# The last expert's output goes to the last layer's first group of tokens on the chip, not through memory

## What was changed

The eighth expert's y no longer goes through memory for the first group. GpSimd gathers that group's rows of the seven other experts (a token of the eighth, or a dropped one, gets a row of zeros) while the eighth computes. `taken` holds, for each of 3 pieces of 96 slots, a matrix of zeros and ones that says which token has which slot; it is made of the tokens' positions by three matmuls and three compares. After the last product y is copied out of its banks, turned by TensorE (`turn_y`), parted in `yh` and `yl`, and added to the turned rows of the others by products with `taken` in the same bank (`add_y`). y is also stored to memory for the other two groups, in one transfer. The second halves of the last layer's weights are loaded as soon as the slots are free, where their low pieces will lie, and parted in place during the first twelve steps (`HIGH_AT`, `LOW_BY_DVE`, `LOW_BY_POOL`). In the first ten steps the in-steps use five banks in turn. The filler matmuls go.

```diff
+        def by_blocks(t):
+
+            return t.rearrange("p (c a r) -> p a c r", c=DC, a=BB)
+
+        def in_order(t):
+
+            return t.rearrange("p (a c r) -> p a c r", c=DC, a=BB)
...
-        H2_FIRST = (0, 1, 2, 6, 0, 1, 2, 7)
+        Y_BANK = (6, 7, 0, 1)
+
+        def rows_of(b):
+
+            return b[0:KP, 0:SB * P].rearrange("m (k d) -> m k d", k=SB)
+
+
+        H2_FIRST = Y_BANK + (2,)
 
         def h2_bank(m):
 
-            return bank(H2_FIRST[m] if m < len(H2_FIRST) else (m - len(H2_FIRST)) % 3)
+            return bank(H2_FIRST[m % 5] if m < 10 else (m - 10) % 3)
 
         def h2_steps_before(m):
 
-            return 0 if m in (0, 1, 2, 3, 7) else m - 3 if m < 11 else m - 2
+            return 0 if m < 5 else m - 4 if m < 10 else m - 2
+
+
+
+        HIGH_AT = {0: (0, 2), 2: (0, 3), 5: (1, 0), 6: (1, 1), 8: (1, 2), 10: (1, 3)}
+        LOW_BY_DVE = {1: (0, 2), 6: (1, 0), 9: (1, 2)}
...
-            return bank((6, 7, 3, 4)[d]) if g == 0 else bank(6 + t_use(4 * g + d)[0])
+            return bank(2 + d) if g == 0 else bank(6 + t_use(4 * g + d)[0])
...
-                sp.wait_ge(s_wl, e * 8 + 4)
-                load_unit(e + 2, 0)
+                if not last:
+                    sp.wait_ge(s_wl, e * 8 + 4)
+                    load_unit(e + 2, 0)
...
-            for c in range(NQ):
-                sp.wait_ge(s_wl, E * 8 - NQ + c + 1)
-                k_ = FC // NQ
-                sp.dma_start(raw[1][:].rearrange("p (c f) -> p c f", c=FC)[:, c * k_:(c + 1) * k_],
-                             wout_unit(1)[:, c * k_:(c + 1) * k_]).then_inc(s_raw[1], 16)
-            store_rows(E - 1)
+
+            sp.wait_ge(s_h, E * FC)
+            load_in_blocks(raw_1[0], w_in[:, F:2 * F], s_u1[0])
+            sp.wait_ge(s_yp, DC)
+            sp.dma_start(raw_1[1][:].rearrange("p (c f) -> p c f", c=FC), wout_unit(1)).then_inc(s_u1[1], 16)
+            for i in range(TG):
+                sp.wait_ge(s_g1[i], 16)
+            sp.wait_ge(s_yf, DC)
+            sp.dma_start(ys[SLOTS - CAP:SLOTS, :].rearrange("(k m) d -> m k d", m=KP), yf[:]).then_inc(s_y7, 16)
             for g in range(NG):
                 for i in range(TG):
                     sp.wait_ge(s_oe, g * TG + i + 1)
...
-            pool.wait_ge(s_yo, 16 * BB * E)
+
+            pool.wait_ge(s_sd[0], 16 * FIRST_OUT)
+            pool.wait_ge(s_sd[1], 16 * (NT - FIRST_OUT))
+            nc.gpsimd.tensor_scalar(idx_o[:], pos[:, 0:TG], -float(CAP), float(SLOTS), ALU.min, ALU.add).then_inc(s_oc, 1)
+            nc.gpsimd.iota(slot_col[:], [[KP, SB]], base=-CAP, channel_multiplier=1,
+                           allow_small_or_imprecise_dtypes=True).then_inc(s_dg, 1)
+            for t in range(TG):
+                nc.gpsimd.tensor_scalar(slot_ps[:, t], ident[:], pos[:, t:t + 1], None, ALU.mult).then_inc(s_dg, 1)
+            pool.wait_ge(s_oc, 1)
+            pool.wait_ge(s_xl, E * DC)
+            pool.wait_ge(s_yo, 16 * BB * (E - 1))
+            for t in range(TG):
+                nc.gpsimd.indirect_dma_start(
+                    out=x2e[:, t, :], out_offset=None,
+                    in_=ys[0:SLOTS - CAP + 1, :], in_offset=bass.IndirectOffsetOnAxis(ap=idx_o[:, t:t + 1], axis=0),
+                    bounds_check=SLOTS - CAP, oob_is_err=False).then_inc(s_g1[t], 16)
+
+            def low_piece(which, c):
+
+                pool.wait_ge(s_wh, 8 * E + NQ * which + c + 1)
+                nc.gpsimd.tensor_tensor(piece(wl[2 + which], c), piece(raw_1[which], c), piece(wh[2 + which], c).bitcast(F32),
+                                        ALU.subtract).then_inc(s_wlp, 1)
 
...
-            for t in range(TG):
-                gather(t)
             def rational(m):
...
+                if m in LOW_BY_POOL:
+                    low_piece(*LOW_BY_POOL[m])
                 if f in G_AT and g < NG - 1:
+                    pool.wait_ge(s_y7, 16)
                     pool.wait_ge(s_x2l, 4 * g + 4)
...
+            def low_piece_by_blocks(n, slot, c):
+
+                dve.wait_ge(s_wh, n + 1)
+                for f in (2 * c, 2 * c + 1):
+                    ins = nc.vector.tensor_tensor(in_order(piece(wl[slot], f, FC)), by_blocks(piece(raw[1], f, FC)),
+                                                  in_order(piece(wh[slot], f, FC)).bitcast(F32), ALU.subtract)
+                ins.then_inc(s_wl, 1)
...
+            def token_of_slot(k_):
+
+                dve.wait_ge(s_tp, 1)
+                nc.vector.tensor_scalar(taken[:, k_], bank(Y_BANK[1])[0:KP, 0:GN], slot_col[0:KP, k_:k_ + 1], None,
+                                        ALU.is_equal).then_inc(s_tk2, 1)
...
-            y_out(E - 1)
-            for c in range(2 * NQ):
-                low_piece(E * 8 + c, 2 + c // NQ, c // NQ, c % NQ)
-
+            for d in (1, 3):
+                dve.wait_ge(s_yp, d + 1)
+                nc.vector.tensor_copy(yT[:, d], bank(2 + d)[:, 0:CAP]).then_inc(s_yd, 1)
+            for d in range(DC):
+                dve.wait_ge(s_yh, d + 1)
+                d_ = slice(d * P, (d + 1) * P)
+                nc.vector.tensor_tensor(yl[:, :, d_], rows_of(bank(Y_BANK[d])), yh[:, :, d_].bitcast(F32), ALU.subtract
+                                        ).then_inc(s_yl, 1)
+
+            def last_low_piece(which, c):
+
+                dve.wait_ge(s_wh, 8 * E + NQ * which + c + 1)
+                nc.vector.tensor_tensor(piece(wl[2 + which], c), piece(raw_1[which], c), piece(wh[2 + which], c).bitcast(F32),
+                                        ALU.subtract).then_inc(s_wl, 1)
...
+            for c in range(2):
+                last_low_piece(0, c)
...
+                if m in LOW_BY_DVE:
+                    last_low_piece(*LOW_BY_DVE[m])
...
+            def high_piece_by_blocks(slot, c):
+                for f in (2 * c, 2 * c + 1):
+                    ins = nc.scalar.activation(in_order(piece(wh[slot], f, FC)), by_blocks(piece(raw[1], f, FC)), ACT.Copy)
+                ins.then_inc(s_wh, 1)
...
-                if c == NQ:
-                    act.wait_ge(s_w2d, E * 8)
-                if c < NQ:
-                    act.wait_ge(s_raw[0], 16 * (E - 1 + 3 * DC))
-                else:
-                    act.wait_ge(s_raw[1], 16 * (E + 1 + NQ))
-                high_piece(2 + c // NQ, c // NQ, c % NQ)
-
+            for d in (0, 2):
+                act.wait_ge(s_yp, d + 1)
+                nc.scalar.activation(yT[:, d], bank(2 + d)[:, 0:CAP], ACT.Copy).then_inc(s_ya, 1)
+            for d in range(DC):
+                act.wait_ge(s_yr, d + 1)
+                nc.scalar.activation(yh[:, :, d * P:(d + 1) * P], rows_of(bank(Y_BANK[d])), ACT.Copy).then_inc(s_yh, 1)
+
+            def last_high_piece(which, c):
+
+                if c == 0:
+                    act.wait_ge(s_u1[which], (16 * DC, 16)[which])
+                nc.scalar.activation(piece(wh[2 + which], c), piece(raw_1[which], c), ACT.Copy).then_inc(s_wh, 1)
 
             def x2_high(g, d):
...
+                if m == 0:
+                    act.wait_ge(s_y7, 16)
...
+                if d == 0:
+                    act.wait_ge(s_wl, 8 * E)
+                act.wait_ge(s_yl, d + 1)
+                nc.scalar.activation(yf[:, :, d * P:(d + 1) * P], rows_of(bank(Y_BANK[d])), ACT.Copy).then_inc(s_yf, 1)
+            for c in range(2):
+                last_high_piece(0, c)
...
+                if m in HIGH_AT:
+                    last_high_piece(*HIGH_AT[m])
...
-            for e in (E - 2, E - 1):
-                expert(E // 2 - 1, e % 2, False, e == E - 1)
+            expert(E // 2 - 1, 0, False, False)
+            pe.wait_ge(s_dg, 1 + TG)
+            for t in range(TG):
+                last = nc.tensor.matmul(bank(Y_BANK[1])[:, t * P:(t + 1) * P], ones[:], slot_ps[:, t], start=True, stop=True)
+            last.then_inc(s_tp, 1)
+            expert(E // 2 - 1, 1, False, True)
             w2_step(E - 1, 1, FC - 1)
-            pe.wait_ge(s_yt, E * DC)
-            pe.wait_ge(s_wl, 4 * (2 * E - 1))
-            keep_busy(38, bank(0), wh[0])
-
+
+            def turn_y(d):
+
+                if d % 2:
+                    pe.wait_ge(s_yd, d // 2 + 1)
+                else:
+                    pe.wait_ge(s_ya, d // 2 + 1)
+                if d == 1:
+                    pe.wait_ge(s_tk2, SB)
+                if d == 2:
+                    pe.wait_ge(s_hh, E * FC)
+                    pe.wait_ge(s_hl, E * FC)
+                for k_ in range(SB):
+                    last = nc.tensor.transpose(bank(Y_BANK[d])[0:KP, k_ * P:(k_ + 1) * P], yT[:, d, k_ * KP:(k_ + 1) * KP],
+                                               ident[:])
+                last.then_inc(s_yr, 1)
+
+            def turn_others(d):
+
+                for i in range(TG):
+                    if d == 0:
+                        pe.wait_ge(s_g1[i], 16)
+                    nc.tensor.matmul(bank(2 + d)[:, i * P:(i + 1) * P], x2e[:, i, d * P:(d + 1) * P], ident[:],
```

(104 more changed lines are left out.)

6 lines of the change are left out of this document (3 added, 3 removed).

## The program it belongs to

```python
x = attn_out.transpose(0, 2, 1, 3).reshape(B * S, H * D)      # 1152 x 512
# moe: expert_idx = argmax(x @ w_gate); pos[i] = count of earlier tokens of this expert
for i in kept: disp[expert_idx[i], pos[i]] = x[i]             # capacity 288
h = np.maximum(np.einsum('ecd,edf->ecf', disp, w1), 0.0)      # 8 experts, f = 1024
y = np.einsum('ecf,efd->ecd', h, w2)
out[i] = gate_w[i] * y[expert_idx[i], pos[i]]                 # 0 if not kept
# last layer: d_ff = 2048
h = x @ w_in
P = a[0] + a[1] * h + a[2] * h**2 + a[3] * h**3
Q = 1.0 + abs(b[0]) * abs(h) + abs(b[1]) * h**2
return (P / (Q + 1e-06)) @ w_out
```

## Baseline

| | |
|---|---|
| time, median of 3 runs | 792.28 us (792.05 to 793.22) |
| profiled execution's own time | 790.87 us |
| its span | 789.1 us |
| granted TensorE clock, mean | 0.988 |
| TensorE busy | 750.9 us (95%) |
| VectorE busy | 664.5 us (84%) |
| ScalarE busy | 496.7 us (63%) |
| GpSimd busy | 368.5 us (47%) |

### One profiled run, no edit

One profiled execution on the slowest core, in us unless ns is written; L12 is line 12 of the kernel. 1 busy time (PEld: TensorE's weight loads), 2 busy tenths in 40 slices (PEclk: granted clock), 3 DMA queues, 4 the chain that ended last, 5 costly groups with the idle time before them and its releaser, 6 DMA issues.

```text
span 789.1 us, 15796 instructions
## 1 busy us (share of the span) xinstructions
PE 750.9 (95%) x5482; PEld 700.7 (89%) x5482; DVE 664.5 (84%) x1677; ACT 496.7 (63%) x898; POOL 368.5 (47%) x540
## 2 busy tenths in 40 slices
PE   5899999999999999899999999999899999999997
PEld 4788899898888888789999999999779898998996
DVE  3999999999999999986666766675759998888885
ACT  6677777566677776474444444444547877677674
POOL 3746665554558785362000000000059778666764
PEclk8899999999999999999999999999999999999999
DMA  8640000800000203015475768686810002001001
GB/s 184 155 184 14 1 16 1 225 8 13 15 2 15 108 2 108 2 43 216 137 243 168 230 180 256 175 208 185 238 54 27 1 1 81 1 0 41 1 1 40
DMA packets 60811, 70.63 MB, mean 90 GB/s; under 512 B 21953, under 2 KB 40769, under 8 KB 60738
## 3 DMA queue, kind: packets, MB, share of 16 engines
q1 hardware_dynamic: 59298, 64.98, 28.6%
q0 software_dynamic: 1440, 4.72, 1.8%
HBM read 55.53 MB, written 14.16 MB: 88 GB/s over the span
## 4 chain that ended last, share of the span: by engine, by line
PE 58%; DVE 27%; DMA 5%; issue 5%; ACT 2%; POOL 2%; SPq 1%; DVEq 0%; ACTq 0%; POOLq 0%
PE bank L1564 16%; PE bank L1566 15%; PE bank L1565 15%; DVE best L801 9%; DVE pairs L803 6%; PE bank L1435 3%; DVE best L822 3%; DVE pairs L784 3%; DVE pairs L820 3%; DMA slots_out<-y_blocks 2%; PE bank L1411 2%; PE bank L1401 2%; DMA slot_rows<-slots_in 1%; DMA k_rows<-in_k 1%; DVE joined L831 1%
## 5 line engine op out<-in xcount | busy, mean ns | idle before, releaser
L1066 DVE RECIPROCAL r<-c 128x384 f32<-128x384 f32 x48 | 122.4, 2551 | 20.6 <-POOL c L740 19.7
L801 DVE MAX8 best<-pairs 128x8 f32<-128x288 f32 x288 | 116.8, 450 | 0.0
L1137 ACT ACTIVATE probsT<-bank 96x768 f32<-96x768 f32 x72 | 58.1, 807 | 90.8 <-PE bank L1418 88.4
L729 POOL DMA_INDIRECT x_rows<-slots_out,slot_index x9 | 10.5, 1165 | 210.2 <-DMA slots_out<-y_blocks 208.6
L1435 PE MATMUL bank<-v_rows,probsT 96*128 96x65 f32 (+1 forms) x960 | 105.8, 263 | 2.6 <-ACT probsT L1137 2.5
L1435 PEld LDWEIGHTS bank<-v_rows,probsT 96*128 96x128 f32 (+1 forms) x960 | 101.9, 181 | 6.8 <-ACT probsT L1137 5.6
L989 DVE TENSOR_TENSOR wl<-raw,wh 128x1024 fp32r<-128x1024 f32 x72 | 87.2, 1218 | 19.0 <-ACT wh L1245 18.9
L803 DVE MATCH_REPLACE8 pairs<-best,pairs 128x288 f32<-128x288 f32 x216 | 95.7, 450 | 0.0
L1262 ACT ACTIVATE hTh<-bank 128x288 fp32r<-128x288 f32 x64 | 26.4, 413 | 102.5 <-PE bank L1566 102.5
L629 POOL TENSOR_TENSOR pairs<-scores 128x288 int32<-128x288 int32 x72 | 57.5, 799 | 66.3 <-ACT scores L1123 66.0
L1245 ACT ACTIVATE wh<-raw 128x1024 fp32r<-128x1024 f32 x72 | 75.1, 1051 | 4.1 <-DMA raw<-in_moe_w_out 3.2
(11 more groups left out here) (160 smaller groups left out, 2195.5 us busy)
## 6 DMA issues: line engine op xcount, KB each, us to landing
raw<-in_moe_w SPq DMA_DIRECT2D x15, 2048.0 KB, 8.9
slots_in<-zeros SPq DMA_DIRECT2D x18, 256.0 KB
slots_out<-y_blocks SPq DMA_DIRECT2D x32, 144.0 KB, 8.1
raw<-in_moe_w_in SPq DMA_DIRECT2D x8, 512.0 KB, 8.0
slot_rows<-slots_in SPq DMA_DIRECT2D x28, 144.0 KB, 9.0
v_rows<-in_v SPq DMA_DIRECT2D x16, 144.0 KB, 4.2
out_rows<-out_rows SPq DMA_DIRECT2D x9, 256.0 KB, 2.4
q_rows<-in_q SPq DMA_DIRECT2D x8, 256.0 KB, 3.3
```

The costliest lines, as they stand in the source:

```text
L801: ins = nc.vector.max(best, cur)
L1066: nc.vector.reciprocal(rS[x][:], cS[x][:]).then_inc(s_d2, 1)
L1137: nc.scalar.activation(pT[x % 2][:], turned(x)[0:KP, 0:KJ * P], ACT.Exp, scale=SCALE).then_inc(s_ex, 1)
```

## Forecast, written ahead of the run

TensorE, busy from 606 to 780 us, was taken to set the end, so an earlier last-layer start comes off it. 792.3 - 10 (earlier start) + 2.5 (waits) = 784.8 us, range 781.5 to 788.5.

## Timing with the edit

About level: a run takes 0.39% less time than it did.

| | before | changed |
|---|---|---|
| time, median of 5 runs each | 792.05 us (790.91 to 793.22) | 787.91 us (787.50 to 790.43) |
| ratio to before, 95% interval | | 0.9961 [0.9945, 0.9977] |
| profiled execution's own time | 790.87 us | 790.43 us |
| its span | 789.1 us | 788.6 us |
| last product of the last expert to first in-step | 561.37 to 579.43, 18.1 us | 561.97 to 568.64, 6.7 us |

The kernel is faster, by 4.1 us of medians and 1.8 to 4.4 us by the interval of the ratio. Forecast were 784.8 us, a gain of 7.5. The profiled execution of the changed kernel is the slowest of its five and is only half a microsecond ahead of that of before, so its trace has a smaller gain than the medians. The last row of the table is the length of the last layer in a trace.

What follows compares the result with a forecast made beforehand.

Steps and rivals of the forecast that it cites:

- The start of the last layer, forecast 10 us earlier: Between last expert and last layer: first in-step about 8 us after the last product instead of 18, minus 10 us.
- the 0.5 us of exposed copies: Between the layers: ScalarE's and VectorE's copies run beside most of TensorE's work, leaving about 0.5 us exposed.
- the estimate of 7 to 8 us of work: Between the layers: TensorE's 24 transposes and 24 products, at most 9.5 us, estimated at 7 to 8 with cheaper transposes.
- The waits given back, forecast 2.5 us: First steps of the last layer: parting pieces on ScalarE, VectorE and GpSimd cost 2.5 us of TensorE waits.
- the sum: Whole kernel: 792.3 us, minus 10 at the layer border, plus 2.5 of TensorE waits, gives 784.8 us.
- the 2.7 that was scaled from its rows: First steps: each of GpSimd's 3 low pieces takes about 2.7 us, scaled from 384 columns in 1.02 us.
- the lag of four steps: First steps: this lag and five banks absorb part of the pieces' delay, leaving 2.5 us of TensorE waits charged.
- the two pieces: Ahead of the first step's terms: two high pieces on ScalarE, 1.05 us each, within the 2.5 us charge.
- the way to slower: Last layer: pieces, late loads, y store wait and lower clock chain up, eating over 10 us: about 794 us; slower 0.04.

## Looking back

### Why the prediction was right in direction and wrong in size

**Main cause.** The change won what was foreseen at the border of the layers, and the last layer then lost most of it again in its first eleven steps, because the parting of the second weights into high and low pieces held up the chain ScalarE, GpSimd, VectorE that makes g, the result of the rational function. From its first matmul to the end the last layer took 209.7 us in the trace before and 220.0 us in the changed kernel, 10.3 us more, while it began 10.8 us earlier. With the parting left out it took 211.8 us (0.9896 of the time before, against 0.9961 and 0.9979 in two measurements of the changed kernel), and with the late weight loads left out too 209.9. With all of it kept, but moved to where no VectorE subtraction with two SBUF inputs meets a busy GpSimd and few pieces stand ahead of step 10, the layer took 210.0 us and the kernel 0.9851. The early start was never the limit.

**The start of the last layer, forecast 10 us earlier: right.** The first in-step came 6.7 us behind the last expert's last product in place of 18.1, and 10.8 us earlier in the trace (568.64 for 579.43 us). TensorE was busy all through 561.3 to 570 us at full clock, so even the 0.5 us of exposed copies was too much, and the estimate of 7 to 8 us of work was slightly high. The other experts' rows were there in time.

**The waits given back, forecast 2.5 us: the step that failed.** The trace has 3.9, 1.6 and 2.2 us of TensorE's waits, 7.7 in all, and behind two of them 3.2 us lost to a granted clock of 0.50 to 0.57, for which the sum had no term: 10.9 us for 2.5. That the parting would hold up the chain was the right mechanism; its size was wrong, for four reasons, of which no one is by far the largest.

1. Subtractions held up by GpSimd. A low piece on VectorE was priced at the 1.22 us that it takes beside an idle GpSimd. Among the steps three such pieces took 2.33, 1.85 and 1.66 us; with two more pieces moved into the steps one took 6.75, with the three gathers moved 7.78 us. A one-input instruction that takes as long alone took 1.29 us in the changed kernel's places and in that of the 7.78 us. That replacement alone shortened the layer by 3.1 us (2.1 us by the ratios, 0.9953 for 0.9979) in the changed kernel, and by 7.3 us (9 by the ratios, 0.993 for 1.0044) in the one with the gathers moved. GpSimd pays too: its piece took 3.39 in place of 2.40 us where the two met. The Trainium skill, in "SBUF — State Buffer", section "Who interferes with whom", has the rule: a VectorE instruction with two SBUF inputs contends with a GpSimd instruction that reads SBUF, and one with at most one SBUF input, outside the modes in which VectorE uses both ports for it, does not. The runs agree on both halves, 7.78 us against 1.29.
2. The pieces' own length. With the low pieces among the steps left out, VectorE's and GpSimd's, the kernel took 0.9921, 4.6 us less than the changed kernel, and the layer 215.0 us, 5.0 less; with the held-up subtractions taken off, about 2 to 2.5 us are that length and what GpSimd's low piece of g waits for. The prediction had these lengths right (GpSimd 2.4 us for the 2.7 that was scaled from its rows) and gave too much to the lag of four steps. The wait of 2.2 us ahead of the eleventh step is mostly of this kind: with the one-input instructions it was still 1.6 us, it stayed at 1.9 us when all low pieces among the steps went to GpSimd, and in the kernel with the pieces moved away from the meeting it fell from 2.2 to 0.4 us when the second product's pieces were made a few steps later.
3. What stands ahead of step 0's terms. ScalarE waited 2.34 us for the first late load, which had landed only 13 us after the first of its four parts was issued, and then made two pieces in 2.0 us. Its terms began at 573.96 us, and step 0's product was in PSUM by 571. The prediction saw the two pieces and no wait for the load. The second late load ran beside the first but explains little of its length: a load of the same shape at 523.3 us, with only a y store beside it, took 11.1 us for its slowest part, and this one 11.9. Moving the two pieces into the steps was no cure: 1.0037 of the time before, by reason 1.
4. The clock. The prediction kept it for the way to slower and put it at nothing in the sum. It costs 3.2 us in the trace, but as a consequence of the waits: filler matmuls in them kept it up in one place, a later wait brought it down in another, and the time stayed at 0.9986.

**The way to slower (794 us): not met by the change, but near.** Its mechanism, each delay starting the next, is what happened when the gathers moved by a few steps (794.8 us) or two pieces moved behind step 0 (795.0 us). The placement of the pieces in the changed kernel was close to a much worse one.

**Left open.** Without low pieces among the steps the layer took 215.0 us, and without any parting 211.8: the 3.2 us between them are ScalarE's high pieces, the two low ones ahead of step 0 and the wait for the load, and were not divided. That the layer's lengths are of one trace each, and that the parts may not simply add, stays a limit of these figures. The changed kernel gained less in its second measurement than in the first, but its last layer was as long in both traces; times of one kernel lie 5 us apart, and the traces show the same spread in when the last expert ends (558.7 to 563.7 us). What makes that spread, ahead of the last layer, was not looked into.

### What to carry to other kernels

Before work is moved from a gap into a pipeline, price it beside the engines that are busy there, not by the row of the gap: a subtraction of two SBUF tensors on VectorE cost 1.2 us beside an idle GpSimd and up to 7.8 us beside a busy one. Place such instructions where GpSimd rests, or give VectorE at most one SBUF input (its products with one operand in PSUM kept their 0.62 us here), and look for them in the trace by their greatest duration, not the mean. When a pipeline of four engines starts earlier, count what stands ahead of its first terms, loads included: with 4.3 us there TensorE's first wait was 3.9 us in spite of its lead of four steps. And where whole times scatter by 5 us, compare the changed stretch itself in the traces: it repeated here to 0.1 us.

### What the runs showed of the hardware that was not expected

A VectorE subtraction with two SBUF inputs that meets GpSimd does not only wait for the one GpSimd instruction in progress. With the three gathers moved, the 1.22 us subtraction was in progress from 605.65 to 613.43 us, across six GpSimd instructions with no pause between them, and ended 1.1 us after the first pause, about its own length; those of 2.33, 3.72, 6.75 and 7.82 us in other traces ended 1.1 us after a pause too. Not every meeting goes so. In the changed kernel the subtraction from 606.31 us got in when the GpSimd instruction in progress ended, at 607.08, and was done at 608.16, and it was GpSimd's next one, begun at 607.02, that was held: 3.39 for 2.40 us. What decides which of the two goes first no run shows. The Trainium skill, in "SBUF — State Buffer", section "SBUF: two separate sides", says that whichever starts first has the shared ports for its whole instruction while the other blocks. The meeting at 607 us agrees; the 7.78 us do not, since the subtraction had begun ahead of five of the six that went first. A copy is held too: GpSimd's copy of 128 x 1024 took 1.04 us with no VectorE subtraction beside it and 2.03 us behind one, while VectorE's own copy of that size, GpSimd idle, took 0.69 us.
